# Pooled attention with a Mish feed-forward block on Trainium2: the values matmuls turned round, value weights stationary in column tiles

## Chip, cores and metric

One core of one Trainium2 chip (eight cores, two dies) runs the whole program as one launch. The metric is the device time of one execution in microseconds (us); lower is better.

## What is computed

Attention over 4 batches of 8 heads, 1152 keys, head size 64, with neighbouring queries averaged (576 pooled queries), then a feed-forward block with the Mish activation over the 2304 tokens. All in float32.

```python
q_pool = q.reshape(B, H, S // 2, 2, D).mean(axis=3)
scores = scale * np.matmul(q_pool, k.transpose(0, 1, 3, 2))
scores = scores - np.max(scores, axis=-1, keepdims=True)
attn = np.exp(scores)
attn = attn / (np.sum(attn, axis=-1, keepdims=True) + 1e-09)
attn_out = np.matmul(attn, v)
x = attn_out.transpose(0, 2, 1, 3).reshape(B * S // 2, H * D)
h = x @ w_in
g = h * np.tanh(softplus(h))
out = g @ w_out
```

## The kernel before

The kernel is written engine by engine; each engine runs its own program in the order in which it is written, and semaphores hold them together. There is no scheduler: the order of each loop body is the order on the engine.

**Units and steps.** Two heads make a pair (16 pairs). The 576 queries of a pair are cut in two, which gives 32 units: an even unit takes 256 queries of both heads (`width(u)` 256, 512 columns in all), an odd one 320 (640 columns). The keys lie in 9 blocks of 128 (`KB`). Step s of the attention loop makes the scores of unit s, block by block, t = 0 to 8; in the same step the maximum of unit s-1 is finished, subtracted and exponentiated, and the values matmuls of units s-2 and s-1 run. There are 33 steps, the last without scores.

**Scores.** Scores lie transposed: keys on partitions, queries along the free dimension. TensorE (PE) makes block t of both heads by four float32r matmuls (`scores`, L404 and L405) into one of two PSUM slots; ScalarE (ACT) copies it to SBUF (`keep`, L562, tile `sT`); VectorE (DVE) takes the running maximum over the blocks (`max_block`, L697, tile `M`), which frees the slot: scores of block t wait for the maximum of block t-2.

**Maximum.** In step u+1, PE transposes `M` (`turn_max`, L413, at t = 0 and 1), DVE reduces it (`row_max`, L704), PE spreads the negative maximum over the partitions again by a float32 matmul with the identity (`spread_max`, L422, at t = 2 and 3), ACT copies that to `m_bc` (`keep_max`, L570), and GpSimd (POOL) adds it to the nine blocks in three instructions of three blocks (`subtract`, L352). ACT exponentiates in three groups of three blocks (`exp_group`, L580): group 0 at t = 6 and group 1 at t = 8 of step u+1, group 2 at t = 2 of step u+2.

**Values.** `values` (L441) takes `sT` as the stationary operand, 128 keys by 128 queries at a time, and streams 65 columns past it: the 64 value columns of the head and a column of ones, which gives the sum of the exponentials. An even unit has 4 such tiles for each block, an odd unit 5, the middle one of which holds queries of both heads and streams 130 columns. Blocks 0 and 1 of unit s-1 are taken at t = 7 and 8 of step s, the other seven at t = 0 to 6 of step s+1: one block of values behind each block of scores. Two PSUM banks `o_ps` take the units by turns. `normalize` (DVE, at t = 7) adds 1e-9 to the sums (L721), takes the reciprocal of 4 or 6 columns (L723) and scales (L728) into `x_nat`; `turn_x` (PE, L450, at t = 8) transposes that and `keep_x` (ACT, L587, L590) copies it into `xT`, the input of the feed-forward block.

**Next pair.** At t = 4 to 6, PE transposes the keys (even steps, `prep_k`, L371) or the pooled queries (odd steps, `prep_q`, L383) of the next pair, ACT takes their rounded part (`keys_hi`, two instructions, L548; `queries_hi`, L555) and DVE the rest (`keys_lo`, two instructions, L676; `queries_lo`, L685).

**The ring.** All small PSUM results (transposed keys and queries, `mt`, `bc`, `xt`) go through two banks in the order of the list `RING`; `bank_free` makes PE wait until what was put there two places earlier has been read.

**Feed-forward.** `hidden` (L473 to L475) and `project` (L494 to L496), three float32r matmuls for each product, follow. The values of the last unit stand between `hidden(1)` and `hidden(2)`, `turn_x` of it after `hidden(2)`, and `project(0)` behind that.

## Time and profile before

| | |
|---|---|
| median of 3 runs | 1047.99 us (1045.22 to 1049.54) |
| the profiled execution, its own time | 1051.8 us |
| span of its trace | 1050.0 us |
| PE busy (matmul) | 984.1 us, 94% of the span |
| ACT, DVE, POOL busy | 494.4, 428.2, 413.8 us |
| mean granted TensorE clock | 0.958 of full speed |

The span is the time from the first to the last instruction in the trace; the execution's own time is 1.8 us longer. PE stands for the matmuls, PEld for the weight loads beside them. Busy shares are averages: the attention steps fill the first 626 us or so, with work on all engines; the feed-forward block behind them is nearly all PE. A matmul's duration in the trace contains its way through the array, so two matmuls that follow each other overlap in the table, and what one costs is read from start to start.

### The profile page before, as it was taken

How to read it: one execution, taken by the hardware profiler on the slowest of the kernel's cores; microseconds unless marked ns; L12 is line 12 of the kernel's file. 1: busy time of each engine (PE TensorE's matmuls, PEld its weight loads, DVE VectorE, ACT ScalarE, POOL GpSimd, SP SyncE). 2: the span in 40 equal slices, each digit the busy share in tenths (PEclk: the TensorE clock that was granted, in tenths of full speed). 3: DMA queues.
4: the chain of work that ended last, by engine and by line, in shares of the span. 5: the costliest groups of instructions: out<-in, count | busy, mean ns of one | idle time of the engine just before them, and what ended most of it. 6: DMA issues, size and time to landing. Idle time of an engine off the chain costs nothing.

```text
span 1050.0 us, 15539 instructions
## 1 busy us (share of the span) xinstructions
PE 984.1 (94%) x6384; PEld 903.9 (86%) x6384; DVE 428.2 (41%) x722; ACT 494.4 (47%) x717; POOL 413.8 (39%) x151
## 2 busy tenths in 40 slices
PE   5899999999999999999999988899999999999998
PEld 4798998998989989899899877688888888888897
DVE  4546445455554554645645442533121211312111
ACT  4567767676676767767767653322101110120110
POOL 2558668577676775865857660000000000000000
PEclk9789989998998999999999998899999999999999
DMA  7512112112121121211210111200100000010010
GB/s 170 170 47 56 36 46 69 24 46 69 23 67 48 24 69 46 47 45 47 69 23 2 23 38 44 81 0 1 41 1 1 33 8 1 1 41 1 1 41 21
DMA packets 90502, 42.42 MB, mean 40 GB/s; under 512 B 75840, under 2 KB 81984, under 8 KB 90432
## 3 DMA queue, kind: packets, MB, share of 16 engines
q1 hardware_dynamic: 90432, 41.43, 15.0%
q8 instruction: 51, 0.84, 0.3%
q14 instruction: 19, 0.16, 0.0%
HBM read 36.70 MB, written 4.72 MB: 39 GB/s over the span
## 4 chain that ended last, share of the span: by engine, by line
PE 83%; ACT 9%; DVE 3%; issue 3%; DMA 0%; POOL 0%; SPq 0%; DVEq 0%
PE o_ps L441 23%; PE s_ps L404 8%; PE s_ps L405 6%; PE s_ps L473 6%; PE s_ps L475 6%; PE s_ps L474 6%; ACT sT L580 4%; PE o_ps L494 4%; PE o_ps L495 4%; PE o_ps L496 4%; PE ring L422 3%; PE ring L494 3%; PE ring L496 3%; PE ring L495 3%; ACT sT L562 2%
## 5 line engine op out<-in xcount | busy, mean ns | idle before, releaser
L352 POOL TENSOR_TENSOR sT<-sT,m_bc 128x1536 f32<-128x1536 f32 (+2 forms) x96 | 363.4, 3814 | 199.8 <-ACT m_bc L570 199.8
L441 PE MATMUL o_ps<-v,sT 128*128 128x65 f32 (+1 forms) x2592 | 342.1, 281 | 33.3 <-ACT sT L580 33.3
L441 PEld LDWEIGHTS o_ps<-v,sT 128*128 128x128 f32 x2592 | 331.4, 202 | 40.6 <-ACT sT L580 40.5
L562 ACT ACTIVATE sT<-s_ps 128x512 f32<-128x512 f32 (+1 forms) x288 | 187.5, 651 | 190.8 <-PE s_ps L405 190.1
L697 DVE TENSOR_TENSOR M<-s_ps,M 128x512 f32<-128x512 f32 (+1 forms) x224 | 169.6, 757 | 172.8 <-ACT sT L562 171.6
L404 PE MATMUL s_ps<-q_hi,kT 128*128 128x256 f32 (+1 forms) x576 | 197.0, 355 | 4.3 <-DVE M L697 2.7
L405 PE MATMUL s_ps<-q_lo,kT 128*128 128x256 f32 (+1 forms) x576 | 170.2, 309 | 0.0
L580 ACT ACTIVATE sT<-sT 128x1536 f32<-128x1536 f32 (+1 forms) x96 | 157.2, 1640 | 0.7 <-POOL sT L352 0.3
L611 ACT ACTIVATE t_sb<-s_ps 128x1024 f32<-128x1024 f32 x36 | 36.9, 1026 | 256.1 <-PE s_ps L475 255.5
L758 DVE CAST g_hi<-t_sb 128x1024 fp32r<-128x1024 f32 x36 | 25.0, 694 | 262.5 <-PE ring L496 244.0
L473 PE MATMUL s_ps<-x_hi,w_in_hi 128*128 128x512 f32 (+1 forms) x320 | 118.9, 372 | 6.1 <-DVE w_in_lo L741 6.1
L404 PEld LDWEIGHTS s_ps<-q_hi,kT 128*128 128x128 f32 x576 | 117.6, 204 | 6.8 <-DVE M L697 4.6
L474 PE MATMUL s_ps<-x_lo,w_in_hi 128*128 128x512 f32 (+1 forms) x320 | 118.5, 370 | 0.0
L475 PE MATMUL s_ps<-x_hi,w_in_lo 128*128 128x512 f32 (+1 forms) x320 | 118.5, 370 | 0.0
L405 PEld LDWEIGHTS s_ps<-q_lo,kT 128*128 128x128 f32 x576 | 118.1, 205 | 0.0
L473 PEld LDWEIGHTS s_ps<-x_hi,w_in_hi 128*128 128x128 f32 x320 | 60.9, 190 | 16.7 <-DVE w_in_lo L741 6.4
L474 PEld LDWEIGHTS s_ps<-x_lo,w_in_hi 128*128 128x128 f32 x320 | 60.9, 190 | 10.2
L475 PEld LDWEIGHTS s_ps<-x_hi,w_in_lo 128*128 128x128 f32 x320 | 60.8, 190 | 10.1
L494 PE MATMUL o_ps<-w_out_hi,g_hi 128*128 128x512 f32 x160 | 63.4, 396 | 4.0 <-DVE w_out_lo L746 4.0
L495 PE MATMUL o_ps<-w_out_lo,g_hi 128*128 128x512 f32 x160 | 63.2, 395 | 0.0
L496 PE MATMUL o_ps<-w_out_hi,g_lo 128*128 128x512 f32 x160 | 63.2, 395 | 0.0
L676 DVE TENSOR_TENSOR kT<-ring,kT 64x384 fp32r<-64x384 f32 x96 | 53.3, 555 | 5.3 <-ACT kT L548 3.6
(55 smaller groups left out, 959.2 us busy)
## 6 DMA issues: line engine op xcount, KB each, us to landing
k_raw<-in_k_dram SPq DMA_DIRECT2D x32, 288.0 KB, 4.2
v<-in_v_dram SPq DMA_DIRECT2D x32, 288.0 KB, 4.2
q_raw<-in_q_dram SPq DMA_DIRECT2D x16, 512.0 KB, 4.9
w_in_raw<-in_moe_w_in_dram SPq DMA_DIRECT2D x8, 512.0 KB, 8.2
w_out_raw<-in_moe_w_out_dram SPq DMA_DIRECT2D x8, 512.0 KB, 5.1
out_dram<-o_sb SPq DMA_DIRECT2D x16, 256.0 KB, 2.4
q_tail<-in_q_dram SPq DMA_DIRECT2D x16, 64.0 KB, 4.5
out_dram<-o_sb SPq DMA_DIRECT2D x4, 128.0 KB, 2.3
```

The lines of the kernel that those rows point to most:

```text
L352: pool.tensor_tensor(dst, dst, row, ALU.add).then_inc(sub_done, 1)
L404: pe.matmul(dst, keys, q_hi[p % 2][:, h, c0:c0 + w], start=True, stop=False)
L405: last = pe.matmul(dst, keys, q_lo[p % 2][:, h, c0:c0 + w], start=False, stop=True)
L441: last = pe.matmul(dst[:, c:c + n], src[:, t, i * PART:(i + 1) * PART], rhs, start=(t == 0 and i == 0), stop=(t == KB - 1), skip_group_che ...
L473: pe.matmul(o, hi, x_hi[:, a, 0:tok], start=(a == 0), stop=False)
L474: pe.matmul(o, hi, x_lo[:, a, 0:tok], start=False, stop=False)
L475: last = pe.matmul(o, lo, x_hi[:, a, 0:tok], start=False, stop=(a == KT_N - 1))
L494: pe.matmul(o, g_hi[i % 2][:, rows], w_out_hi[g][:, m, :], start=first, stop=False)
L495: pe.matmul(o, g_hi[i % 2][:, rows], w_out_lo[g][:, m, :], start=False, stop=False)
L562: act.activation(s_block(u, t).rearrange("p (h c) -> p h c", h=2), s_slot(u, t)[:, :, 0:width(u)], ACT.Copy).then_inc(kept, 1)
L580: act.activation(b, b, ACT.Exp).then_inc(exp_done, 1)
L697: dve.tensor_tensor(m, s_slot(u, t)[:, :, 0:width(u)], before, ALU.max).then_inc(max_step, 1)
```

## The change

Four things change, all in the attention steps; the feed-forward block stays.

- **Values.** The value block of a head (128 keys by 64) becomes the stationary operand and the 256 or 320 columns of `sT` stream past it (L439 in the changed kernel). Head 0 uses the left half of the array's columns, head 1 the right half. The sums come from further matmuls with a stationary block of ones, 32 columns wide (L444); head and parity of the block choose one of four column quarters. The result is already transposed, so `x_nat`, `turn_x` and `keep_x` go.
- **Three visits.** The values of a unit run in three visits, blocks 0 to 3 at t = 8 of step u+1, blocks 4 and 5 at t = 1 and blocks 6 to 8 at t = 4 of step u+2.
- **Normalization.** DVE copies the four partial sums (`keep_sums`, L703, t = 4), PE adds and spreads them by a matmul with `halves` (`total`, L451, t = 6), DVE takes the reciprocal of 256 or 320 columns (L711) and multiplies straight into `xT` (L714, L718; `normalize`, t = 6). There is one bank `o_ps` and one bank `sum_ps`, so visit 0 of a unit waits for the normalization of the unit before.
- **Maximum.** POOL subtracts block by block; ACT exponentiates in groups of 2, 2, 2, 2 and 1 blocks, at t = 5, 7, 8 and at t = 1, 2 of the next step. `spread_max` becomes a transpose (L424), and `keep_max` moves from ACT to DVE (L690).

The core of the diff:

```diff
+    EXPS = [(0, 2), (2, 4), (4, 6), (6, 8), (8, 9)]
+    VISITS = [(0, 4), (4, 6), (6, 9)]
...
-        o_ps = [ps(f"o_ps{i}", [PART, 512]) for i in range(2)]
+        o_ps, sum_ps = ps("o_ps", [PART, 512]), ps("sum_ps", [PART, 512])
...
             if step >= 2:
-                RING.append(("xt", step - 2))
+                RING.append(("total", step - 2))
...
+            def subtract(u, t):
+                if t == 0:
                     pool.wait_ge(mbc_ready, 2 * u + 2)
-                pool.tensor_tensor(dst, dst, row, ALU.add).then_inc(sub_done, 1)
+                pool.tensor_tensor(s_block(u, t), s_block(u, t), m_bc[u % 2][:], ALU.add).then_inc(sub_done, 1)
...
+            def values(u, j):
+                p, w = u // 2, width(u)
+                t0, t1 = VISITS[j]
+                pe.wait_ge(exp_done, 5 * u + sum(e1 <= t1 for _, e1 in EXPS))
+                if j == 0:
+                    pe.wait_ge(v_loaded[p % 2], 32 * (p // 2 + 1))
+                    wait(pe, norm_done, u)
+                    wait(pe, part_ready, u)
+                for t in range(t0, t1):
+                    for h in range(2):
+                        pe.matmul(o_ps[h * HALF:(h + 1) * HALF, 0:w], v_sb[p % 2][:, t, h, :],
+                                  sT[u % 3][:, t, h * w:(h + 1) * w], start=(t == 0), stop=(t == KB - 1))
+                for t in range(t0, t1):
+                    for h in range(2):
+                        i = 2 * h + t % 2
+                        last = pe.matmul(sum_ps[32 * i:32 * (i + 1), 0:w], ones[:],
+                                         sT[u % 3][:, t, h * w:(h + 1) * w], start=(t < 2), stop=(t >= KB - 2))
                 last.then_inc(pv_done, 1)
...
+            def total(u):
+                pe.wait_ge(part_ready, u + 1)
+                bank_free(pe, "total", u)
+                pe.matmul(bank("total", u)[:, 0:width(u)], halves[:], part[:, 0:width(u)],
+                          start=True, stop=True).then_inc(total_full, 1)
...
+                    if step >= 2 and t == 1:
+                        values(step - 2, 1)
+                    if step >= 2 and t == 4:
+                        values(step - 2, 2)
+                    if step >= 2 and t == 6:
+                        total(step - 2)
+                    if 1 <= step < UNITS and t == 8:
+                        values(step - 1, 0)
...
+                dve.wait_ge(total_full, u + 1)
                 wait(dve, norm_done, u)
+                dve.reciprocal(recip[:, 0:w], bank("total", u)[:, 0:w]).then_inc(recip_done, 1)
+                dve.wait_ge(recip_done, u + 1)
+                c0 = b * MAIN + half * 2 * PART
+                last = dve.tensor_tensor(xT[:, g, c0:c0 + 2 * PART], o_ps[:, 0:2 * PART], recip[:, 0:2 * PART],
+                                         ALU.mult)
```

On PE before, in an odd step around t = 3: the last two score matmuls of a block, the spreading of the maximum, the values of one block of an odd unit (five tiles), and the next block's first score matmul.

```order
L404 MATMUL s_ps<-q_hi_60,kT_58 128x320
L405 MATMUL s_ps<-q_lo_62,kT_58 128x320
L422 MATMUL ring<-ident,neg_m 128x128 x2
L441 MATMUL o_ps<-v_66,sT_65 128x65 x2
L441 MATMUL o_ps<-v_66,sT_65 128x130
L441 MATMUL o_ps<-v_66,sT_65 128x65 x2
L404 MATMUL s_ps<-q_hi_60,kT_58 128x320
```

Such a block of values stands behind every block of scores of the step.

On PE of the changed kernel, an even step from t = 4 on, from the keys' transposes ahead of visit 2 to the maximum's transposes of the next step (`part` holds the copied sums):

```order
L373 MATMUL ring<-ident,k_raw 128x128 x3
L439 MATMUL o_ps<-sT_66,v_68 64x256 x6
L444 MATMUL sum_ps<-sT_66,ones 32x256 x6
...
L373 MATMUL ring<-ident,k_raw 128x128 x3
L451 MATMUL ring<-part,halves 128x256
L406 MATMUL s_ps<-q_hi_62,kT_60 128x256
...
L439 MATMUL o_ps<-sT_67,v_68 64x320 x8
L444 MATMUL sum_ps<-sT_67,ones 32x320 x8
```

Behind the blocks 5, 6 and 7 of scores there are no values any more; they stand in heaps behind blocks 1, 4 and 8, and `total` stands ahead of the scores of block 7.

On DVE of the changed kernel, the same stretch with its waits, from the copied sums to the last running maximum of the step (L653 is `keys_lo`, L674 `max_block`):

```order
L653 TENSOR_TENSOR kT_60<-ring,kT_60 64x384 [waits k_hi_done]
L653 TENSOR_TENSOR kT_60<-ring,kT_60 64x384
L674 TENSOR_TENSOR M_70<-s_ps,M_70 128x512 [waits max_step,kept]
L653 TENSOR_TENSOR kT_60<-ring,kT_60 64x384 [waits k_hi_done]
L653 TENSOR_TENSOR kT_60<-ring,kT_60 64x384
L711 RECIPROCAL recip<-ring 128x256 [waits norm_done,total_full]
L714 TENSOR_TENSOR xT<-o_ps,recip 128x256 [waits recip_done]
L674 TENSOR_TENSOR M_70<-s_ps,M_70 128x512 [waits max_step,kept] x2
```

The reciprocal now covers the full width of the unit and stands behind the keys' work of t = 6 and ahead of the running maxima of blocks 7 and 8.

## Rows read from the trace of the kernel before

**Rows 1.** The page, its fourth part: the chain that ended last, by engine.

```profile
PE 83%; ACT 9%; DVE 3%; issue 3%; DMA 0%; POOL 0%; SPq 0%; DVEq 0%
```

**Rows 2.** Timeline of DVE: first running maximum of steps 6 and 30 (start, length).

```profile
127.80 0.69 DVE L697 TENSOR_TENSOR M<-s_ps,sT 128x512 f32<-128x512 f32 x1 [1.45 <-ACT sT L562]
...
584.87 0.69 DVE L697 TENSOR_TENSOR M<-s_ps,sT 128x512 f32<-128x512 f32 x1 [1.44 <-ACT sT L562]
```

**Rows 3.** Timeline of PE: all values of the last unit in one go.

```profile
646.40 10.16 PE L441 MATMUL o_ps<-v,sT 128*128 128x65 f32 x90
```

**Rows 4.** Timeline of PE, ACT and DVE: one block of scores, copied and maximized.

```profile
317.14 0.36 PE L404 MATMUL s_ps<-q_hi,kT 128*128 128x256 f32 x1
317.46 0.29 PE L404 MATMUL s_ps<-q_hi,kT 128*128 128x256 f32 x1
317.58 0.28 PE L405 MATMUL s_ps<-q_lo,kT 128*128 128x256 f32 x1
...
317.90 0.60 ACT L562 ACTIVATE sT<-s_ps 128x512 f32<-128x512 f32 x1 [0.77 <-PE s_ps L405]
...
318.53 0.69 DVE L697 TENSOR_TENSOR M<-s_ps,sT 128x512 f32<-128x512 f32 x1 [1.45 <-ACT sT L562]
```

**Rows 5.** Groups of PE by shape: count, busy us, mean ns, idle before.

```profile
L441 PE MATMUL o_ps<-v,sT 128*128 128x65 f32 x2304 | 322.1, 275 | 33.3 <-ACT sT L580 33.3
...
L405 PE MATMUL s_ps<-q_lo,kT 128*128 128x320 f32 x288 | 90.1, 321 | 0.0
L405 PE MATMUL s_ps<-q_lo,kT 128*128 128x256 f32 x288 | 80.1, 297 | 0.0
L441 PE MATMUL o_ps<-v,sT 128*128 128x130 f32 x288 | 68.5, 322 | 0.0
...
L422 PE MATMUL ring<-ident,neg_m 128*128 128x128 f32 x288 | 43.1, 277 | 0.0
```

**Rows 6.** Waits from 100 to 680 us: total us, times, longest.

```profile
PE o_ps L441 <- ACT sT L580: 29.9, 28, 1.7
```

**Rows 7.** Windows: length, busy time of PE, PEld, DVE, ACT, POOL; granted clock; DMA.

```profile
327.20:330.60 3.40, 1.71 (x16) 1.51 (x14) 2.43 (x5) 3.34 (x5) 3.40 (x1) 1.00 0.61 139
330.70:334.00 3.30, 3.30 (x17) 3.30 (x17) 1.80 (x6) 1.02 (x2) 3.30 (x2) 0.50 0.67 207
...
311.90:315.30 3.40, 2.77 (x22) 2.60 (x22) 2.26 (x9) 2.16 (x4) 3.40 (x2) 1.00 0.75 170
```

**Rows 8.** Timeline of ACT in an odd step: instructions that follow each other.

```profile
301.48 0.70 ACT L562 ACTIVATE sT<-s_ps 128x640 f32<-128x640 f32 x1 [1.22 <-PE s_ps L405]
302.08 1.80 ACT L580 ACTIVATE sT<-sT 128x1920 f32<-128x1920 f32 x1
303.77 0.38 ACT L570 ACTIVATE m_bc<-ring 128x256 f32<-128x256 f32 x1
```

**Rows 9.** Groups of ACT by shape.

```profile
L580 ACT ACTIVATE sT<-sT 128x1536 f32<-128x1536 f32 x48 | 71.1, 1481 | 0.0
L548 ACT ACTIVATE kT<-ring 64x384 fp32r<-64x384 f32 x96 | 46.1, 480 | 8.4 <-PE ring L371 7.8
```

**Rows 10.** Groups of DVE by shape.

```profile
L697 DVE TENSOR_TENSOR M<-s_ps,M 128x640 f32<-128x640 f32 x112 | 92.2, 823 | 93.5 <-ACT sT L562 93.4
...
L676 DVE TENSOR_TENSOR kT<-ring,kT 64x384 fp32r<-64x384 f32 x96 | 53.3, 555 | 5.3 <-ACT kT L548 3.6
...
L704 DVE TENSOR_REDUCE neg_m<-ring 128x2 f32<-128x256 f32 x48 | 20.0, 417 | 32.9 <-PE ring L413 32.9
...
L723 DVE RECIPROCAL recip<-sums 128x6 f32<-128x6 f32 x16 | 3.1, 192 | 0.6
L723 DVE RECIPROCAL recip<-sums 128x4 f32<-128x4 f32 x16 | 2.8, 178 | 0.6
```

**Rows 11.** Groups of POOL by shape: a subtraction over one block.

```profile
L352 POOL TENSOR_TENSOR sT<-sT,m_bc 128x640 f32<-128x640 f32 x1 | 1.5, 1536 | 0.0
```

**Rows 12.** Timeline of PE: the first projection behind the attention steps.

```profile
666.45 0.76 PE L494 MATMUL o_ps<-w_out_hi,g_hi 128*128 128x512 f32 x1 [4.02 <-DVE w_out_lo L746]
```

More of the change, by code:

```diff
@@ L86, in pooled_attention_mish_ffn @@
         ident = place("ident", [PART, PART])
+        ones = place("ones", [PART, 32])
+        halves = place("halves", [PART, PART])
         xT = place("xT", [PART, HP, TOK])
@@ L357, in _ @@
                     sum_q(step // 2 + 1)
-                for g in range(3):
-                    subtract(step - 1, g)
+                for t in range(9 - share(step - 1)):
+                    subtract(step - 1, t)
         @block.tensor
@@ L425, in spread_max @@
                 last.then_inc(bc_full, 1)
-            def values(u, t):
-                p = u // 2
-                dst, src, v_t = o_ps[u % 2], sT[u % 3], v_sb[p % 2][:, t]
-                if t % 3 == 0:
-                    pe.wait_ge(exp_done, 3 * u + t // 3 + 1)
-                if t == 0:
-                    pe.wait_ge(v_loaded[p % 2], 32 * (p // 2 + 1))
-                    wait(pe, norm_done, u - 1)
-                c = 0
-                for i in range(n_tiles(u)):
-                    mixed = u % 2 == 1 and i == 2
-                    rhs = v_t.rearrange("p a d -> p (a d)") if mixed else v_t[:, 0 if i < 2 else 1]
-                    n = 2 * (D + 1) if mixed else D + 1
-                    last = pe.matmul(dst[:, c:c + n], src[:, t, i * PART:(i + 1) * PART], rhs,
-                                     start=(t == 0 and i == 0), stop=(t == KB - 1), skip_group_check=True)
-                    c += n
-                last.then_inc(pv_done, 1)
@@ L521, in _ @@
                             prep_q(3 * nxt + t - 4)
-                    if step >= 2 and t < 7:
-                        values(step - 2, t + 2)
-                    if 1 <= step < UNITS and t >= 7:
-                        values(step - 1, t - 7)
-                    if t == 8 and step >= 2:
-                        turn_x(step - 2)
+                    if step >= 2 and t == 1:
[6 more added lines that the diff above has]
+                        values(step - 1, 0)
             hidden(0)
             hidden(1)
-            for t in range(KB):
-                values(LAST, t)
+            for j in range(3):
+                values(LAST, j)
             hidden(2)
-            turn_x(LAST)
-            pe.wait_ge(xt_read, UNITS)
+            total(LAST)
+            pe.wait_ge(norm_done, UNITS)
             for i in range(N_UNITS):
@@ L649, in _ @@
             w_in_hi_part(2)
-            for g in range(3):
-                exp_group(LAST, g)
+            for e in range(5):
+                exp_group(LAST, e)
             for i in range(N_UNITS):
@@ L657, in _ @@
                 mish(i)
-                if i == 0:
-                    keep_x(LAST)
                 if c == 0:
@@ L714, in subtract, with keep_sums @@
                 dve.tensor_tensor(b, b, row, ALU.add).then_inc(share_done, 1)
+            def keep_sums(u):
+                dve.wait_ge(pv_done, 3 * (u + 1))
+                wait(dve, total_full, u)
+                dve.tensor_scalar(part[:, 0:width(u)], sum_ps[:, 0:width(u)], EPS / 2, None,
+                                  ALU.add).then_inc(part_ready, 1)
             def normalize(u):
-                nt = n_tiles(u) + u % 2
-                acc = o_ps[u % 2][:, 0:nt * (D + 1)].rearrange("p (i c) -> p i c", c=D + 1)
@@ L719, in normalize @@
-                dve.wait_ge(pv_done, 9 * (u + 1))
+                b, g = divmod(u // 2, HP)
+                half, w = u % 2, width(u)
+                dve.wait_ge(total_full, u + 1)
                 wait(dve, norm_done, u)
-                dve.tensor_scalar(sums[:, 0:nt], acc[:, :, D], 1e-9, None, ALU.add).then_inc(norm_step, 1)
-                dve.wait_ge(norm_step, 2 * u + 1)
-                dve.reciprocal(recip[:, 0:nt], sums[:, 0:nt]).then_inc(norm_step, 1)
-                dve.wait_ge(norm_step, 2 * u + 2)
@@ L739, in w_in_lo_part @@
+                last.then_inc(norm_done, 1)
             def w_in_lo_part(n):
@@ L781, in _ @@
                         row_max(step - 1, t)
+                    if step >= 1 and 2 <= t < 4:
+                        keep_max(step - 1, t - 2)
                     if step == UNITS and 2 <= t < 4:
@@ L788, in _ @@
                             queries_lo(3 * nxt + t - 4)
-                    if t == 7 and step >= 2:
+                    if t == 4 and step >= 2:
+                        keep_sums(step - 2)
+                    if t == 6 and step >= 2:
                         normalize(step - 2)
@@ L794, in _ @@
             w_in_lo_part(2)
+            keep_sums(LAST)
             normalize(LAST)
```

131 lines of the change are left out of this document (48 added, 83 removed).

## Prediction

> **What bounds the kernel now.** I read the chain that ended last first: 83% of it is PE [rows 1]. Then the length of a step: between the first running maximum of step 6 and that of step 30 lie 457.07 us for 24 steps [rows 2], so a pair of steps (one even, one odd) takes 38.1 us, and the attention part is some 32 such steps. Is PE full in them? Its work in a pair goes from start to start. Values: the last unit's 90 instructions take 10.16 us in one go [rows 3], 0.112 us each whether 65 or 130 columns, and a pair has 72 + 90 = 162 of them: 18.1 us. Scores: 0.12 us each at 256 columns [rows 4], 24 ns more at 320 (321 against 297 ns, [rows 5]): 36 x 0.12 + 36 x 0.144 = 9.5 us. The 51 small transposes and spreads of a pair at 0.11: 5.6 us. Together 33.2. PE also stood idle for 29.9 us in 28 waits on the exponentials [rows 6], 2.1 a pair. The rest, 2.8, is the clock: a stretch in which PE was busy for 1.71 of 3.4 us (it had waited 1.7 for the exponential) was followed by one at half the granted clock, 1.2 of 2.4 GHz; a stretch with 2.77 busy was not [rows 7]. 3.3 us at half clock lose 1.65. So before, a step is PE's work, spread evenly, a block of values behind each block of scores, with little waiting. I ask what each part does to the 38.1.
>
> **The new values matmuls.** A pair gets 36 matmuls of 256 columns and 36 of 320, half for values, half for sums, each f32 and so two instructions (L441 stands 2592 times in the trace for 1296 matmuls, [rows 5]). Price: nothing in the trace streams that much f32 past the array. The 130-column form lasts 47 ns longer than the 65-column form (322, 275), 0.72 ns a column, where f32r needs 24/64 = 0.38; and 130 columns fit into the 0.112 of an instruction, at most 0.86 a column. I take 0.86, as the upper of two near bounds: 0.22 and 0.275 an instruction, 0.44 and 0.55 a matmul. One after the other they make 36 x 0.44 + 36 x 0.55 = 35.7 us. With the two halves always side by side and the four quarters too, 8.9 + 4.5 = 13.4. No row shows two matmuls side by side, so these are the bounds. I take half, 17.9: PE takes its instructions in order, the two of one matmul need the same columns of the array, so the second of one can run beside the first of the next, and no more, in halves and quarters alike. That is nearly the 18.1 of before: turning the values round saves PE nothing.
>
> The Trainium skill (TensorE: Matmul & The Clock Gate, Part 3) gives 2.38 times for three column tiles; if two gain 1.59 and four 3.17 by that, an estimate, the term is 16.8 (17.85 / 1.59 + 17.85 / 3.17) and the sum some 16 us lower. No run here shows it.
>
> **Changes of width.** Each visit goes from full columns to halves to quarters and back, 18 changes a pair. A matmul of 256 columns lasts 297 ns [rows 5] while the next starts after 0.12 [rows 4], so 0.18 is flight. Each change costs between nothing and that flight, 0 to 3.2 a pair; no row is nearer to either end, and I take 1.6. The Trainium skill (TensorEngine Tiling (Array Packing), Key Properties) speaks against the change here: a change of tiling mode drains the array. By it the pair pays the 3.2 and the kernel 24 us more than by my middle.
>
> **The order.** Values in heaps leave the scores of other blocks without cover. I walk a pair in three intervals. Chain of a block: scores start, copy 0.76 us later, copy 0.60, maximum 0.03 later, 0.69 long [rows 4], scores of the block after next 0.06 later: 2.14; with 320 columns 0.87 + 0.73 + 0.82 + 0.06 = 2.48 [rows 8, 10]. On ACT an instruction starts about 0.1 before the end of the one ahead [rows 8].
> - *A, end of visit 0 to visit 1*: two blocks of scores, the maximum's transposes, no wait: 1.5 even, 1.6 odd.
> - *B, visit 1 to visit 2*: scores of block 4 wait for the maximum of block 2: 2.14 + 0.48 + 0.33 (transposes) = 2.95 even, 2.48 + 0.58 + 0.33 = 3.4 odd. PE's own work would be 2.3 and 2.6. The spreads at half their instructions are counted here.
> - *C, visit 2 to visit 0*, even. ACT: copy of block 5 at 0.76, keys 1.25 to 2.22 (2 x 0.48, [rows 9]), exponential of two blocks from 2.25 (1280 columns: 1.48 for 1536 less 256 x 0.83 ns, by the 1.80 for 1920, is 1.27, [rows 8, 9]), copy of block 6 from 3.42, keys to 4.9. DVE: keys of t = 6 behind that, 2 x 0.555 [rows 10], to 6.0. `total` is ready by then: the ring makes it wait for the keys of t = 5 on DVE, at 3.4, and the scores of block 7 behind it start at 3.9. Then the reciprocal. 4 columns took 178 ns, 6 took 192: 7 ns a column, 1.94 us for 256 and 2.39 for 320. (The lower bound is that of another DVE read of PSUM, 0.42 for 256 columns, [rows 10].) Multiply, also 0.42: 8.5. Visit 0 waits for it, since there is one `o_ps`; the exponentials that it needs end at 6.7. PE has 3.0 us of work in these 8.5. Odd: the queries take one instruction of about half a microsecond where the keys take two, on ACT and on DVE; the two-block exponential is 1.06 and the copies 0.1 longer: the queries' rest of t = 6 ends at 4.9, the reciprocal at 7.35, two multiplications (0.42 and 0.2) at 8.05; PE has 3.7.
> - Visits, four matmuls a block two at a time: 0.88 a block for an even unit, 1.1 for an odd one. Even step: 1.76 + 2.64 for the even unit, 4.4 for visit 0 of the odd one; odd step: 2.2 + 3.3 and 3.5.
>
> Even 1.5 + 1.76 + 2.95 + 2.64 + 8.5 + 4.4 = 21.75; odd 1.6 + 2.2 + 3.4 + 3.3 + 8.05 + 3.5 = 22.05. Together 43.8, with 1.6 for widths 45.4.
>
> **The clock.** In C, PE stands still for over 3 us at a stretch, nearly twice as long as the wait of 1.7 that is followed by half clock [rows 7]. I count one such stretch of 3.3 us a step, 1.65 lost, 3.3 a pair; bounds 1.65 (as often as now) and 6.6 (twice as long). Pair: **48.7 against 38.1**.
>
> **What costs nothing, and its cover.** Nine single subtractions at 1.54 [rows 11] are 13.9 us of POOL for a wide unit; cover is a step of 22. In steps near 14 POOL would be the bound. The copy of the maximum, now on DVE, stands in B behind the block's maximum, whose chain is counted. `turn_x` and `keep_x` fall away; `total` (0.44, 0.55) stands in C, where PE waits.
>
> **The end.** The last normalization now waits for `total`, issued behind `hidden(2)`; reciprocal and multiplications, 3.0, go ahead of the work for which `project(0)` already waited 4.02 [rows 12]: +3. The last unit's values, 9 x 1.1 = 9.9, cost what they did.
>
> **Sum.** Steps 2 to 31 are 15 pairs: 15 x 10.6 = 159, + 3 = 162. Profiled execution 1051.8 + 162 = 1213.8; the median of the runs is 3.8 lower: **1210 us**.
>
> **Rivals.**
> 1. *The column tiles do not overlap*, so the change does not do what it is written for. 35.7 in place of 17.9: 15 x 17.8 + 10 for the last unit, 1210 + 277 = 1487. For it: no row shows overlap. Against: halves and quarters are separate columns and separate PSUM partitions.
> 2. *Halves and quarters overlap fully*: 13.4, 15 x 4.5 = 68 less: 1142. Then C is the bound, and it is longer than its cover all the same.
> 3. *The reciprocal costs what other DVE reads do* (0.42): C falls to 7.0 and 6.15, where ACT's chain ends, 3.4 a pair, 51 in all: 1159. Against: 178 and 192 ns.
> 4. *Faster: f32 streams at the price of f32r and the tiles overlap fully.* Place: the visits. Price: 0.12 and 0.144 an instruction, so values 36 x 0.264 / 2 and sums 36 x 0.264 / 4 = 7.1 a pair, 10.8 less; if widths cost nothing and the clock falls no more often than now, 43.8 - 10.8 + 2.8 = 35.8, 15 x 2.3 = 35 under before: 1016 with the end. It decides below 9.4 us for the 72 matmuls, 0.13 each (I take 0.25). Against: 47 ns for 65 columns.
>
> **How the numbers follow.** My forecast 0.50 (own range 1140 to 1285: widths and clock at their upper bounds, 53.6 a pair, give 1283; with both at their lower bounds, 45.5 a pair, 1162, and tiles that overlap a little better lead on to rival 2); rival 1 0.14; rival 2 0.15; rival 3 0.08; rival 4 0.10; something near no change 0.03. The range runs from below rival 4 to 1285 and leaves out rival 1 and a little beside it: 1010 to 1285. Half a percent, 5 us, is about what the runs can tell from no change (they lie 4 apart). Faster by more: 0.10; within: 0.04; slower: 0.86.
>
> **What would show it.** Right: steps of 22 to 25 us; PE idle at the first values matmul of visit 0 for 3 us, ended by DVE's `xT` (L714, L718); reciprocals of about 1.9 and 2.4 us; the granted clock below 0.958 in the attention steps; 72 values and sums matmuls taking about 18 us of PE a pair. Wrong: visits of four blocks under 2.5 us (rivals 2, 4) or over 7 (rival 1), a reciprocal under 0.6 us, or visit 0 waiting for the exponential instead.

## The result, and the profile after

| | before | after |
|---|---|---|
| median of the runs compared (us) | 1046.7 (1045.22 to 1049.54) | 1144.4 (1141.67 to 1147.16) |
| ratio, 95% interval | | 1.093 [1.0892, 1.0967] |
| span of the trace (us) | 1050.0 | 1142.4 |
| PE busy, share of the span | 984.1, 94% | 967.6, 85% |
| a pair of steps (us) | 38.1 | 44.4 |

The kernel became 9.3% slower: forecast in sign, 66 us less than the predicted 1210. In the lines of the changed kernel, L406 and L407 are the scores, L415 and L424 the maximum's transposes, L439 the values, L444 the sums, L451 `total`; L564 copies the scores, L574 exponentiates, L653 and L662 make the rest of the keys and queries, L674 is the running maximum, L711 the reciprocal, L714 the multiplication. A bracket at the end of a line gives the idle time of the engine before it and the instruction that the profile takes to have ended it, here called the label. The chain that ended last, by engine, in the changed kernel (before: [rows 1]):

```profile
PE 66%; ACT 14%; POOL 9%; DVE 5%; issue 5%; DMA 0%; SPq 0%; ACTq 0%; DVEq 0%
```

PE's share of the chain fell from 83% to 66%: the kernel now waits more for other engines. The timeline of DVE in the changed kernel, the first running maximum of steps 6 and 30 (before: [rows 2]):

```profile
138.04 0.69 DVE L674 TENSOR_TENSOR M<-s_ps,sT 128x512 f32<-128x512 f32 x1 [0.55 <-ACT sT L564]
...
670.46 0.69 DVE L674 TENSOR_TENSOR M<-s_ps,sT 128x512 f32<-128x512 f32 x1 [0.55 <-ACT sT L564]
```

24 steps in 532.42 us, 44.4 a pair, 6.3 more than before. 15 pairs of it are 94 us, and 3 are added at the end, where the first projection, which had waited 4.02 [rows 12], waits 7.06; timeline of PE in the changed kernel:

```profile
759.74 0.77 PE L494 MATMUL o_ps<-w_out_hi,g_hi 128*128 128x512 f32 x1 [7.06 <-DVE w_out_lo L729]
```

Where do the 6.3 come from? The waits of PE in the changed kernel over the same 24 steps (total us, times, longest):

```profile
PE o_ps L439 <- ACT sT L574: 66.7, 24, 3.1
PE ring L451 <- DVE kT L653: 20.0, 12, 1.7
PE s_ps L406 <- DVE M L674: 15.3, 36, 0.6
PE ring L451 <- DVE q_lo L662: 9.5, 12, 0.8
```

By 12 pairs: visit 0 waits 5.6 us a pair, `total` 2.5 (with the scores of block 7 behind it), the scores for the running maximum 1.3. Together 9.3 a pair, where the same view before gives 27.8 us, 2.3 a pair. The same can be done for the other kernels of this study. In the table, "pair" is from the running maxima of steps 6 and 30, "waits" the sum of PE's waits between them, "clock" half of the time there at half granted clock and outside those waits (an estimate of what it loses), and "own" the rest: the time that PE takes for its instructions, and with it waits of under 0.15 us, which the view does not list. recip_narrow has no row: its profiled execution was a slow one (1147.9 us, mean granted clock 0.838), and its time is the median of the three others.

| kernel | pair | waits | clock | own | median (us) |
|---|---|---|---|---|---|
| before | 38.1 | 2.3 | 2.0 | 33.8 | 1046.7 |
| after | 44.4 | 9.3 | 2.4 | 32.6 | 1144.4 |
| sums_halves | 47.8 | 9.2 | 2.8 | 35.8 | 1197.4 |
| widths | 46.4 | 9.3 | 3.4 | 33.7 | 1177.4 |
| norm_first | 41.2 | 7.3 | 1.2 | 32.7 | 1106.8 |
| recip_narrow_short | 41.0 | 5.8 | 2.7 | 32.4 | 1082.4 |
| spread | 37.4 | 4.3 | 0.3 | 32.8 | 1047.1 |
| b_turn | 36.4 | 2.3 | 1.3 | 32.8 | 1022.5 |
| b_blocks | 35.2 | 1.6 | 0.0 | 33.6 | 1004.3 |
| b_rest | 34.2 | 1.7 | 0.0 | 32.6 | 991.2 |
| b_act | 34.2 | 1.6 | 0.0 | 32.6 | 989.1 |
| b_rest_late | 34.2 | 0.6 | 0.0 | 33.6 | 991.8 |
| b_act_late | 33.9 | 0.5 | 0.0 | 33.4 | 984.1 |

PE's own time fell by 1.1 a pair, about what the new spreading of the maximum saves by itself (b_turn, below); the loss is 7.0 of waits and 0.4 of clock. (The profiled run of norm_first is the lowest of its runs, 1099 to 1109, that of b_turn the highest, 1017 to 1028, and that of b_rest_late the highest, 989 to 999.)

**How the tiles overlap.** Timeline of PE in the changed kernel, visits 1 and 2 of an odd unit, each followed by the next score matmul:

```profile
381.25 1.30 PE L439 MATMUL o_ps<-sT,v 128*64 128x320 f32 x8
382.48 0.75 PE L444 MATMUL sum_ps<-sT,ones 128*32 128x320 f32 x8
383.16 0.41 PE L406 MATMUL s_ps<-q_hi,kT 128*128 128x320 f32 x1
...
386.79 1.84 PE L439 MATMUL o_ps<-sT,v 128*64 128x320 f32 x12
388.55 1.27 PE L444 MATMUL sum_ps<-sT,ones 128*32 128x320 f32 x12
389.75 0.41 PE L406 MATMUL s_ps<-q_hi,kT 128*128 128x320 f32 x1
```

Eight instructions of values take 1.23 us from start to start, eight of sums 0.68. One after the other, at the 0.275 of the prediction, each eight would take 2.2; two and four side by side 1.10 and 0.55, plus 0.13 in either case. A view of PE that begins at 382.45 shows four instructions of the sums if it ends at 382.77, and five if it ends at 382.78:

```profile
382.48 0.48 PE L444 MATMUL sum_ps<-sT,ones 128*32 128x320 f32 x4
...
382.48 0.73 PE L444 MATMUL sum_ps<-sT,ones 128*32 128x320 f32 x5
```

Four start at once, the fifth only some 0.3 us later, and the eight instructions, two passes for each of four matmuls, are two such groups: both passes run beside those of the other quarters. Of the values two start at once. From one group to the next it is 0.27 us in halves and quarters alike (0.22 at 256 columns); the two passes of `total`, one matmul over all columns, lie 0.34 apart at 320.

**Visit 0.** Timelines of DVE, ACT and PE in the changed kernel, end of an even step:

```profile
415.94 1.12 DVE L653 TENSOR_TENSOR kT<-ring,kT 64x384 fp32r<-64x384 f32 x2 [0.18 <-ACT kT L550]
417.09 1.76 DVE L711 RECIPROCAL recip<-ring 128x256 f32<-128x256 f32 x1
418.88 0.42 DVE L714 TENSOR_TENSOR xT<-o_ps,recip 128x256 f32<-128x256 f32 x1
```

```profile
416.42 1.26 ACT L574 ACTIVATE sT<-sT 128x1280 f32<-128x1280 f32 x1
...
418.06 1.27 ACT L574 ACTIVATE sT<-sT 128x1280 f32<-128x1280 f32 x1
```

```profile
419.57 1.33 PE L439 MATMUL o_ps<-sT,v 128*64 128x320 f32 x4 [3.02 <-ACT sT L574]
```

The last exponential that visit 0 needs (blocks 2 and 3) ends at 416.42 + 1.26 = 417.68, the multiplication at 419.30; visit 0 starts 0.27 behind the latter. The label names ACT, whose next exponential (blocks 4 and 5) ends at 418.06 + 1.27 = 419.33, later still, but visit 0 does not wait for that one. It waits for the chain keys' rest, reciprocal, multiplication. In all 24 steps visit 0 starts 0.26 to 0.35 behind the multiplication, and 1.7 to 2.0 behind the last exponential that it needs.

**The clock.** Windows of the changed kernel (columns as in [rows 7]): such a wait, and what comes behind it.

```profile
327.00:329.70 2.70, 1.02 (x7) 0.61 (x5) 2.48 (x4) 2.66 (x5) 2.70 (x3) 1.00 1.03 239
329.90:336.60 6.70, 5.28 (x24) 2.31 (x28) 2.38 (x4) 1.15 (x1) 4.25 (x3) 0.50 0.09 32
```

At 1.2 GHz a group of halves follows the one ahead after 0.53 us here, where it is 0.27 at 2.4, so PE's work takes twice as long. Over the 24 steps 5.7 us a pair are at half clock, 0.8 of them inside waits, where they cost nothing; before it was 4.0, none inside waits.

### The profile page after: what moved, and what is told of

The parts are those of the page before. It is cut to its first block, busy times and chain, and to the rows that moved or that the text cites. A ratio compares the mean times of both kernels' runs of the same rounds, so it can differ in the third digit from the quotient of the medians.

```text
span 1142.4 us, 14839 instructions
## 1 busy us (share of the span) xinstructions
PE 967.6 (85%) x5936; PEld 697.2 (61%) x5936; DVE 511.3 (45%) x738; ACT 468.2 (41%) x669; POOL 441.4 (39%) x342
## 4 chain that ended last, share of the span: by engine, by line
PE 66%; ACT 14%; POOL 9%; DVE 5%; issue 5%; DMA 0%; SPq 0%; ACTq 0%; DVEq 0%
PE o_ps L439 14%; POOL sT L354 9%; PE sum_ps L444 7%; ACT sT L574 7%; PE s_ps L473 6%; PE s_ps L474 6%; PE s_ps L475 6%; ACT sT L564 5%; PE s_ps L406 5%; PE s_ps L407 3%; PE ring L495 3%; PE ring L496 3%; PE ring L494 3%; DVE M L674 2%; ACT kT L550 2%
## 5 line engine op out<-in xcount | busy, mean ns | idle before, releaser
L354 POOL TENSOR_TENSOR sT<-sT,m_bc 128x512 f32<-128x512 f32 (+1 forms) x284 | 392.5, 1422 | 267.6 <-DVE m_bc L690 267.6
L564 ACT ACTIVATE sT<-s_ps 128x512 f32<-128x512 f32 (+1 forms) x288 | 186.8, 649 | 302.3 <-PE s_ps L407 300.0
L439 PE MATMUL o_ps<-sT,v 128*64 128x320 f32 (+1 forms) x1152 | 189.8, 471 | 81.4 <-ACT sT L574 77.8
L406 PE MATMUL s_ps<-q_hi,kT 128*128 128x256 f32 (+1 forms) x576 | 196.7, 356 | 28.6 <-DVE M L674 26.8
L674 DVE TENSOR_TENSOR M<-s_ps,M 128x512 f32<-128x512 f32 (+1 forms) x224 | 169.4, 756 | 110.7 <-ACT sT L564 103.4
L439 PEld LDWEIGHTS o_ps<-sT,v 128*64 128x64 f32 x1152 | 90.1, 153 | 144.7 <-ACT sT L574 87.9
L574 ACT ACTIVATE sT<-sT 128x1024 f32<-128x1024 f32 (+3 forms) x160 | 169.8, 1063 | 15.3 <-POOL sT L354 14.9
L406 PEld LDWEIGHTS s_ps<-q_hi,kT 128*128 128x128 f32 x576 | 111.3, 193 | 90.1 <-DVE M L674 44.0
L407 PE MATMUL s_ps<-q_lo,kT 128*128 128x256 f32 (+1 forms) x576 | 165.0, 301 | 0.0
L407 PEld LDWEIGHTS s_ps<-q_lo,kT 128*128 128x128 f32 x576 | 112.5, 195 | 1.5
L444 PE MATMUL sum_ps<-sT,ones 128*32 128x320 f32 (+1 forms) x1152 | 104.3, 442 | 0.0
L681 DVE TENSOR_REDUCE neg_m<-ring 128x2 f32<-128x256 f32 (+1 forms) x64 | 28.9, 453 | 130.2 <-PE ring L415 130.2
L444 PEld LDWEIGHTS sum_ps<-sT,ones 128*32 128x32 f32 x1152 | 33.0, 117 | 68.3 <-issue 59.6
L711 DVE RECIPROCAL recip<-ring 128x256 f32<-128x256 f32 (+1 forms) x32 | 62.5, 1953 | 6.9 <-PE ring L451 6.5
```

Of the source, the lines that this page charges most:

```text
L354: pool.tensor_tensor(s_block(u, t), s_block(u, t), m_bc[u % 2][:], ALU.add).then_inc(sub_done, 1)
L406: pe.matmul(dst, keys, q_hi[p % 2][:, h, c0:c0 + w], start=True, stop=False)
L407: last = pe.matmul(dst, keys, q_lo[p % 2][:, h, c0:c0 + w], start=False, stop=True)
L439: pe.matmul(o_ps[h * HALF:(h + 1) * HALF, 0:w], v_sb[p % 2][:, t, h, :], sT[u % 3][:, t, h * w:(h + 1) * w], start=(t == 0), stop=(t == KB ...
L444: last = pe.matmul(sum_ps[32 * i:32 * (i + 1), 0:w], ones[:], sT[u % 3][:, t, h * w:(h + 1) * w], start=(t < 2), stop=(t >= KB - 2))
L564: act.activation(s_block(u, t).rearrange("p (h c) -> p h c", h=2), s_slot(u, t)[:, :, 0:width(u)], ACT.Copy).then_inc(kept, 1)
```

## The experiments

### What a column tile and a change of width cost

**sums_halves**: two halves in place of four quarters.

```diff
-        ones = place("ones", [PART, 32])
+        ones = place("ones", [PART, HALF])
...
-                        i = 2 * h + t % 2
-                        last = pe.matmul(sum_ps[32 * i:32 * (i + 1), 0:w], ones[:],
-                                         sT[u % 3][:, t, h * w:(h + 1) * w], start=(t < 2), stop=(t >= KB - 2))
+                        last = pe.matmul(sum_ps[h * HALF:(h + 1) * HALF, 0:w], ones[:],
+                                         sT[u % 3][:, t, h * w:(h + 1) * w], start=(t == 0), stop=(t == KB - 1))
```

> The changed kernel, with the sums in the two column halves like the values (a block of ones 64 wide, two partial sums in place of four). My theory after the result: matmuls on different column tiles run side by side, as many as there are tiles, so the sums double from 4.5 to 8.9 us a pair, and the change from halves to quarters goes (6 of 18 a pair, 0.1 us each in the trace): 3.9 us a pair, 58 us more, about 1203 us. What I had predicted (two at a time whatever the tile width): the sums cost the same and only the changes of width go, about 1135 us.

Measured: 1197.4 us, ratio to before 1.1429 [1.1394, 1.1464]. Timeline of PE in this kernel, visit 1 of an odd unit:

```profile
406.83 1.30 PE L438 MATMUL o_ps<-sT,v 128*64 128x320 f32 x8
407.96 1.25 PE L442 MATMUL sum_ps<-sT,ones 128*64 128x320 f32 x8
```

Without a change of width between them the eight halves take 1.13 us (1.23 in the changed kernel), and the sums now as long as the values. PE's own time rises by 3.1 a pair: 4.5 for sums at half the overlap, less 6 changes of width (0.9 by the next run), less half a group for each of the two visits of three blocks (six quarters need two groups of four, 0.5 a pair) makes 3.1. The clock loses 0.4 more. The theory that tiles overlap by their number holds; two at a time is refuted.

**widths**: the same matmuls, halves and quarters alternating every two blocks.

```diff
-                for t in range(t0, t1):
-                    for h in range(2):
+                for a in range(t0, t1, 2):
+                    for t in range(a, min(a + 2, t1)):
+                        for h in range(2):
...
-                for t in range(t0, t1):
-                    for h in range(2):
+                    for t in range(a, min(a + 2, t1)):
+                        for h in range(2):
```

> The changed kernel with the same matmuls in another order: halves and quarters alternate every two blocks instead of once a visit, so the first and the third visit have two changes of width more each, 8 a pair of steps in all, with the same groups side by side. If a change costs 0.12 us, as read from the gaps at the present changes: 1.0 us a pair, 15 us more, about 1159. If each costs the whole flight of a matmul (0.18 us): 1.4 us a pair, 22 us more, 1166. If a change costs nothing: 1144 +-4.

Measured: 1177.4 us, 1.1252 [1.1213, 1.1291], 33 more than the changed kernel, above either price. Timeline of PE in this kernel, visit 2 of an odd unit:

```profile
310.91 1.30 PE L440 MATMUL o_ps<-sT,v 128*64 128x320 f32 x8
312.14 0.75 PE L445 MATMUL sum_ps<-sT,ones 128*32 128x320 f32 x8
312.82 0.76 PE L440 MATMUL o_ps<-sT,v 128*64 128x320 f32 x4
313.51 0.73 PE L445 MATMUL sum_ps<-sT,ones 128*32 128x320 f32 x4
314.17 0.42 PE L406 MATMUL s_ps<-q_hi,kT 128*128 128x320 f32 x1
```

3.26 us against 2.96 for the same matmuls with two changes fewer: 0.15 a change. PE's own time says nearly the same, (33.65 - 32.64) / 8 = 0.13 for these changes between halves and quarters. The other 1.0 of the 2.0 a pair is clock (2.4 to 3.4), which the expectation had left out. The Trainium skill (TensorEngine Tiling (Array Packing), Key Properties) says that a change of tiling mode drains the array. The trace agrees in that every change costs time; 0.15 is most of the 0.18 that I took for the flight, and no run shows whether the array was empty.

### What visit 0 waits for

**recip_narrow**: the reciprocal over 32 columns.

```diff
-                dve.reciprocal(recip[:, 0:w], bank("total", u)[:, 0:w]).then_inc(recip_done, 1)
+                dve.reciprocal(recip[:, 0:32], bank("total", u)[:, 0:32]).then_inc(recip_done, 1)
...
```

In the lines not shown the multiplications keep their width and read these 32 columns again and again.

> The changed kernel, with the reciprocal taken over 32 columns only and these used for all queries (so the normalization of the other queries is left out). My theory: visit 0 of a unit waits for the normalization on VectorE, and the reciprocal (1.95 us on average) stands on that path. Without it visit 0 waits for the exponential of blocks 2 and 3, which in the changed kernel's trace ends 1.7 us (even step) and 1.5 us (odd step) before visit 0 starts: 3.2 us a pair, 15 pairs, 48 us less, about 1095 us. Rival, by the releaser that the profile names (ScalarE's exponential, 72 us in 26 waits): the reciprocal is not on the path, 1144 us, no change.

Measured: 1089.0 us, 1.0392 [1.0354, 1.043]. 55 us, 3.7 a pair, hang on the width of the reciprocal, though the label of the wait names the exponential.

**norm_first**: the reciprocal and the multiplication ahead of the keys' rest at t = 6.

```diff
+                    if t == 6 and step >= 2:
+                        normalize(step - 2)
...
-                    if t == 6 and step >= 2:
-                        normalize(step - 2)
```

> The changed kernel, with one thing moved on VectorE: at t = 6 the normalization stands ahead of the remaining part of the keys or queries, not behind it. My theory: it starts behind the running maximum of block 6, so visit 0 starts 1.3 us earlier in an even step and 0.4 in an odd one: 1.7 us a pair, 26 us less, about 1118 us. Rival (the exponential releases visit 0): 1144 us, or a little more, since the keys come later.

Measured: 1106.8 us, 1.0573 [1.0531, 1.0614], 38 less than the changed kernel by an exchange of two pieces on DVE. Timelines of DVE and PE in this kernel:

```profile
470.25 1.75 DVE L711 RECIPROCAL recip<-ring 128x256 f32<-128x256 f32 x1
472.04 0.42 DVE L714 TENSOR_TENSOR xT<-o_ps,recip 128x256 f32<-128x256 f32 x1
```

```profile
472.72 4.01 PE L439 MATMUL o_ps<-sT,v 128*64 128x320 f32 x16 [1.59 <-DVE xT L714]
```

The wait is 1.59 and its label now names the multiplication. Both runs say that the normalization ended last. Of the 3.2 that a pair takes less, 2.0 are waits (1.7 were expected) and 1.2 clock, which the expectation had left out.

**recip_narrow_short**: the short reciprocal, and two blocks in the first visit.

```diff
-    VISITS = [(0, 4), (4, 6), (6, 9)]
+    VISITS = [(0, 2), (2, 6), (6, 9)]
...
```

> The changed kernel with the reciprocal taken over 32 columns only (the sums of the other queries are left out of the normalization), and the three visits at blocks 0-1, 2-5 and 6-8, so that the first needs one exponential group instead of two. Theory: with the normalization short, the first visit waits for the second exponential group, about 1.4 us a step; without that wait 2.8 us a pair less than with the short reciprocal alone, 1089 - 42 = about 1047. Rival: the two blocks that move from the first visit to the second lengthen the stretch before the scores of block 2 by as much, and the waiting only moves: 1089 +-8.

Measured: 1082.4 us, 1.0342 [1.0303, 1.0381]: 7 less where 42 were expected, so the rival's number. Waits of PE in this kernel over 24 steps:

```profile
PE o_ps L439 <- DVE xT L715: 24.8, 24, 1.4
PE ring L451 <- DVE kT L653: 20.0, 12, 1.7
```

Visit 0 still waits, 1.0 us each time, and for the multiplication: it starts 0.26 to 0.29 behind it in all 24 steps. The reciprocal of 32 columns takes 0.36, and in an even step the keys' rest ahead of it holds the multiplication back to 0.2 behind the end of the exponential of blocks 2 and 3; only in an odd step does that exponential end later, by 0.3, and there the shorter visit gains something. My theory (the exponential is next in line) saw the second wait and not the third beside it; 2.7 a pair also still goes to the clock. The rival's reason (a longer second visit) was not shown either.

**spread**: every instruction of the changed kernel, visits at t = 2, 4 and 7, sums, total and normalization at t = 8.

```diff
-                    if step >= 2 and t == 1:
-                        values(step - 2, 1)
-                    if step >= 2 and t == 4:
-                        values(step - 2, 2)
-                    if step >= 2 and t == 6:
+                    if step >= 2 and t in (2, 4, 7):
+                        values(step - 2, (2, 4, 7).index(t))
+                    if step >= 2 and t == 8:
                         total(step - 2)
-                    if 1 <= step < UNITS and t == 8:
-                        values(step - 1, 0)
```

> The changed kernel, every instruction kept and only the places moved: the three visits of unit s-2 at t = 2, 4 and 7 of step s (the first one no longer ahead of it at t = 8 of step s-1), the copied sums and the total at t = 8, and the reciprocal with the multiplication behind the last running maximum of the step, so that four blocks of scores and the maximum's transposes lie between the last visit of a unit and the first of the next. Theory (the loss is the order: visit 0 behind the normalization, and intervals of scores without cover; the values themselves are cheaper than before): PE's own work is scores 9.5, values 13.4, widths 2.2, total 1.0, small transposes 5.0, 31 us a pair; with about 1 us of stall a step left, 33 to 34 a pair against 44.4: about 985, between 960 and 1030. Rival (the reciprocal of 1.8 to 2.2 us on DVE delays the running maxima wherever it stands, and the heaps do so too): the pair stays above 40, 1080 or more.

Measured: 1047.1 us, 1.0005 [0.9986, 1.0023]. The order alone was worth 97 us, all of the loss, but the 985 was missed. Waits of PE in this kernel over 24 steps:

```profile
PE ring L415 <- DVE recip L707: 20.1, 24, 1.1
PE ring L451 <- DVE part L699: 16.3, 12, 1.4
PE s_ps L406 <- DVE M L670: 6.9, 24, 0.3
```

No visit waits any more. The reciprocal now holds the ring's bank, which the second transposes of the maximum need, and `total` stands behind the copied sums: 4.3 a pair where I had allowed 2, and own work 32.8 where I had 31. The rival's number (1080 or more) was missed too; its reason is seen in part: the wait that the reciprocal ends is 1.7 a pair, against 5.6 at visit 0 in the changed kernel. No run tries a second bank `o_ps`, with which visit 0 would not have to wait for the normalization of the unit before; what that would bring is not shown.

### What the rest of the change does alone

**b_rest**: the kernel before with all of the change but the values.

```diff
-                for g in range(3):
-                    subtract(step - 1, g)
+                for t in range(9 - share(step - 1)):
+                    subtract(step - 1, t)
...
-                    last = pe.matmul(bank("bc", 2 * u + j)[:, (i - i0) * PART:(i - i0 + 1) * PART],
-                                     neg_m[:, u % 2, i:i + 1].to_broadcast([PART, PART]), ident[:],
-                                     start=True, stop=True)
+                    last = pe.transpose(bank("bc", 2 * u + j)[:, (i - i0) * PART:(i - i0 + 1) * PART],
+                                        neg_m[:, u % 2, i:i + 1].to_broadcast([PART, PART]), ident[:])
...
-                if t % 3 == 0:
-                    pe.wait_ge(exp_done, 3 * u + t // 3 + 1)
+                if t % 2 == 0:
+                    pe.wait_ge(exp_done, 5 * u + t // 2 + 1)
...
-                    if t == 6 and 1 <= step < UNITS:
-                        exp_group(step - 1, 0)
-                    if t == 8 and 1 <= step < UNITS:
-                        exp_group(step - 1, 1)
+                    if 1 <= step < UNITS and t in (5, 7, 8):
+                        exp_group(step - 1, (5, 7, 8).index(t))
...
```

Not shown: the five groups of `exp_group`, and `keep_max`, which moves from ACT to DVE.

> The kernel before, with everything of the change but the values: subtraction block by block, exponentials in groups of 2, 2, 2, 2 and 1, spreading of the maximum by transposes, copy of the maximum on VectorE. My theory: the loss comes from the values, their heaps and their normalization alone, and the rest helps: 9 instructions of TensorE less a pair (1.0 us), the waits for the exponential (2.1) and most of the half clock behind them (up to 2.8) fall away: 16 to 88 us less than before, 960 to 1030 us. Rival: the small pieces cost as much as they bring (nine subtractions and five exponentials in place of three and three), 1047 us or slower, and the loss of the change is partly theirs.

Measured: 991.2 us, 0.9461 [0.9431, 0.9491]. So the change holds a gain of 55 us, and the values with their order cost 153 on top of it. The parts, each alone on the kernel before (b_blocks the first, third and fourth hunk, b_turn the second):

> The kernel before, with one edit: POOL subtracts block by block and ACT exponentiates in groups of 2, 2, 2, 2 and 1 blocks. Theory: the values wait for the exponentials because each group of three blocks waits for three blocks of subtraction; finer pieces take away those waits (2.1 us a pair of steps) and, with them, the stretches at half clock (2.8 us a pair): up to 4.9 us a pair less, about 975 to 1015. Rival: the two more exponentials a unit and the six more subtractions cost ACT and POOL what is won, and PE waits on as before: 1047 or a little above.

Measured: 1004.3 us, 0.9594 [0.956, 0.9629].

> The kernel before, with one edit: the maximum is spread by transposes instead of f32 matmuls, so 9 instructions of PE a pair of steps fall away, about 0.11 us each, 1.0 us a pair. Theory (PE bounds the attention steps): 15 to 16 us less, about 1031. Rival (PE waits elsewhere for what it saves here): no change, 1047 +-4.

Measured: 1022.5 us, 0.9767 [0.9716, 0.9819]. Waits of PE over 24 steps, first in b_blocks, then in b_turn:

```profile
PE ring L448 <- DVE x_nat L724: 19.2, 24, 1.0
```

```profile
PE o_ps L440 <- ACT sT L579: 25.8, 24, 1.7
PE ring L449 <- DVE x_nat L727: 1.9, 12, 0.2
```

In b_blocks the 25.9 us of waiting for the exponential that the same stretch has before are gone, and the half clock behind them too (2.0 to 0.0 a pair); PE then runs into the next wait, `turn_x` for the normalization, 1.6 a pair. b_turn keeps the exponential's wait and takes its 1.0 from PE's own time (33.8 to 32.8), and 0.7 of clock; its four runs lie 12 us apart. The two gains, 41 and 23 us, do not add up to the 55 of b_rest, since part of b_turn's is clock that b_blocks saves as well.

**b_act** is b_blocks and b_turn together, the copy of the maximum still on ACT; **b_rest_late** and **b_act_late** are b_rest and b_act with this, which moves `turn_x` and `keep_x` behind the first block of the next step (`keep_x` likewise, not shown):

```diff
+                    if t == 0 and step >= 3:
+                        turn_x(step - 3)
...
-                    if t == 8 and step >= 2:
-                        turn_x(step - 2)
```

> The kernel before with the block-by-block subtraction, the fine exponential groups and the transposes that spread the maximum, but with the copy of the spread maximum left on ACT. The difference to the run with all of the change but the values (991 us) is the move of that copy to DVE alone. Theory (PE bounds the steps, ACT and DVE both have room): the same, 991 +-4. Rival: on ACT it delays the copies of scores and the exponentials, and PE waits: the sum of the two single edits (1023 and 1004 against 1046) would then be missed, about 1000.

> The kernel before with all of the change but the values (991 us before this run), and the transposes of x_nat with their copies moved from the end of a step to behind the first block of scores of the next. Theory: PE waited 22 us for the normalization there and nothing else was late, so about 18 to 22 us less: 970 to 975. Rival: the next thing is late by as much (the copy on ACT delays the first copies of scores): 991 +-4.

> The same with the transposes of x_nat and their copies moved to behind the first block of scores of the next step. Theory: as with the copy of the maximum on DVE, 18 to 22 us less than its twin in this job: about 972. Rival: ACT, which then holds both copies, makes the scores wait: no gain.

Measured: b_act 989.1 us, 0.9462 [0.9447, 0.9477], the same as with the copy on DVE. b_rest_late 991.8, 0.9478 [0.9456, 0.95]: nothing gained. b_act_late 984.1, **0.9415 [0.9398, 0.9433]**, the fastest kernel here, 5 less than its twin where 18 were expected. Waits of PE over 24 steps in b_act, then in b_act_late:

```profile
PE ring L447 <- DVE x_nat L723: 19.3, 24, 1.0
```

```profile
PE ring L411 <- DVE M L694: 4.1, 24, 0.2
PE s_ps L402 <- DVE M L694: 2.1, 12, 0.2
```

The listed waits fell by 1.1 a pair, but what the table calls PE's own time rose by 0.8 (32.6 to 33.4; 1.1 in b_rest_late). The rise stands where PE waits. Timeline of PE in b_act_late, the last score matmul of a block, `turn_x`, and the maximum's transposes:

```profile
314.65 0.28 PE L403 MATMUL s_ps<-q_lo,kT 128*128 128x256 f32 x1
315.03 0.55 PE L447 MATMUL ring<-ident,x_nat 128*128 128x128 f32 x3
315.76 0.55 PE L411 MATMUL ring<-ident,M 128*128 128x128 f32 x3 [0.18 <-DVE M L694]
```

The first transpose starts 0.38 behind the score matmul, where others follow after 0.12; the normalization ended 0.06 ahead of it. The maximum's transposes start 0.73 behind, where three need 0.33; the last running maximum ended 0.05 ahead. The view counts a wait from the end of the matmul ahead, which overlaps the next one, and lists none under 0.15 us: so it shows 0.18 where PE lost some 0.26 + 0.40. By the same count from start to start, `turn_x` and these transposes stand still for 0.5 us a step on average, where b_act loses 1.0 ahead of `turn_x`; the scores behind them come later too (2.1 us of listed waits), so that little was won.

## Why the prediction was right, and where it was not

The sign and its path were right: visit 0 waits for keys' rest, reciprocal and multiplication, with no scores to cover it. The size of the loss, 162 against 98 us, was not, and my own range (1140 to 1285) held 1144.4 by its edge only.

- **The values matmuls** (17.9 a pair): this step failed in size. Its reason, that PE in order lets only neighbours overlap, "in halves and quarters alike", is refuted: four quarters start at once and take the time of one. A unit has 18 groups of values and 10 of sums, by the measured 0.216 and 0.269 a group 13.6 a pair, next to the 13.4 that stood as a bound and as rival 2: 4.3 a pair or 65 us less. The price of an instruction (0.22 and 0.275) held. The Trainium skill (TensorE: Matmul & The Clock Gate, Part 3) gives 2.38 times for three tiles. By the estimate from it the term would be 16.9; the trace shows more overlap, 2 times for two tiles and 4 for four.
- **Changes of width** (1.6 a pair, bounds 0 to 3.2): 18 at 0.15 make 2.7, nearer to the upper bound, 16 us more in all.
- **The clock** (3.3 a pair): 2.4. The half clock does come behind the long waits, though not in every step (before: 2.0, where I had 2.8 as a remainder).
- **The intervals** (26.0 a pair): right. From the rows around 402 to 420 and 379 to 398 us, A takes 1.69 and 1.81 (1.5 and 1.6 predicted), B 3.16 and 3.63 (2.95 and 3.4), C 8.69 and 7.76 (8.5 and 8.05): 26.7. The differences in A and B are about a change of width each. C came out partly by luck: the reciprocal measured 1.76 and 2.15 where I had 1.94 and 2.39 by a straight line through 4 and 6 columns, while the 0.26 from the multiplication to PE were not in my terms (which for the even C add up to 8.4, not 8.5). The exponential ends 6.8 behind the start of C where I had 6.7.
- **Balance**: 48.7 - 4.3 + 1.1 - 0.9 = 44.6 against 44.4. These three sizes, by 15 pairs, are 61 of the 66 us. Read from the trace in one go: intervals 26.7, visits at full clock 15.3 (changes inside them included), clock 2.4.
- **Turning the values round saves PE nothing**: nearly true, for another reason. From start to start the values take 17.0 a pair in b_act (not 18.1, since they overlap a little with the scores between them) and 15.3 in the changed kernel at full clock; the transposes of x (0.5) go, `total` (0.7) comes, and the first scores behind a visit take 0.5 more. That leaves a gain of 1.0. The own time of the table does not show it (32.6 in both): it also holds the part of each wait that lies under the matmul ahead, some 0.16 us by an estimate from the score matmuls (0.28 long, 0.12 apart), and the changed kernel has 7 waits a pair where b_act has 2.
- **What costs nothing**: subtraction in nine pieces costs nothing, as said, but I did not say that, with the finer exponentials, it is a gain of 41 us by itself, since the walk through the intervals had it built in. Nothing in the sum was wrong by it; the reader was not told that the change carries two gains, this one and the transposes that spread the maximum.
- **Rivals.** 1 (no overlap): refuted by the groups of four. 2: true in its overlap; that its 1142 lies so near to 1144.4 is partly luck, since the changes of width (16 us too little) and the clock (13 us too much) cancel. 3 (a cheap reciprocal): refuted, 1.76 and 2.15, and recip_narrow shows 55 us on it. 4 (faster): its overlap was there, its price was not; 0.27 us a group against its 0.144.
- **The end** (+3): 4.02 to 7.06.
- **What would show it**: I had said that the wait of visit 0 would be ended by DVE's `xT`, and that the exponential in its place would speak against me. The label did name the exponential; only the end times of the three instructions, and the runs, settle it for `xT`. Two other signs were ill chosen. "Visits of four blocks under 2.5 us" was to show rival 2, but by its own price rival 2 gives 2.6 and 3.3; 2.9 and 3.5 were measured at full clock. And the granted clock below 0.958 compared the attention steps with the mean of the whole kernel before, whose attention steps already had 0.948; after, it was 0.936. The steps, 22.2 on average, were as said.

## What to carry to other kernels

Walk the new order step by step with the old durations: that found the intervals of the changed kernel (visit 0 behind keys' rest, reciprocal and multiplication, with one accumulator and no scores left to cover it) within 1 us a pair, while the guess about overlap cost 65 us. A PE saving is worth nothing if what feeds and empties it is put in one chain: here the same instructions in another order ran in 1047 instead of 1144 us. Where a change has several parts, try them alone: 55 us of gain lay hidden in a change that lost 98.

## What the runs showed of the hardware that was not expected

- Column tiles of one array, f32 matmuls of two passes each: two halves or four quarters start together, and the next group follows after 0.27 us at 320 columns and 0.22 at 256, no later with four than with two.
- A change between halves and quarters costs some 0.15 us.
- The reciprocal costs 0.36 us for 32 columns, 1.76 for 256 and 2.15 for 320, some 6 ns a column; at 256 that is four times the multiplication of the same size (0.42).
- A releaser's label can name an instruction that the waiting one does not wait for, when its end falls into the same stretch (419.33 against 419.30 here).
- The list of waits counts from the end of the matmul ahead and leaves out what is under 0.15 us: in b_act_late a pause of PE of 0.26 us is not in it, and one of 0.40 stands as 0.18.
